# Closing the first 512 places of expert 0 before the last row tile is routed, and moving weight loads to the Sync queue

## The edit

The places 0 to 511 of expert 0 (`HEAD` = 4 tiles) are closed once five row tiles are routed: `keep_head` raises the running count of expert 0 to 512 at least, so that rows of the last row tile go behind them, and expert 0 has at least 5 tiles. The four tables are loaded in the steps 20 to 23 of the last row tile and the first rows are gathered at step 26. The products of tiles 0, 1 and 2 are written out, with the routing of the last row tile between their parts; tile 3 runs with the reading of the tile starts inside it. All later tiles follow in loops, unrolled over the experts. The tile starts are read once by each engine, all nine of them, instead of two for each expert. The table in SBUF holds all tiles, and Sync loads the places without waiting for a free slot. Sync, not ScalarE, issues the loads of the weights. In each tile the rows of the next tile are turned later, between the two halves of the down product, and TensorE starts an expert when half of its low weights are ready.

```diff
-    AHEAD = 4
+    HEAD = 4
+    MOST_TILES = N // SLOTS + E2 + HEAD
...
+            if t == NT - 1 and 20 <= s < 20 + HEAD:
+                if s == 20:
+                    sp.wait_ge(scattered[0], 16 * SUB * (NT // 2))
+                    sp.wait_ge(scattered[1], 16 * SUB * (NT // 2 - 1))
+                head_slots(sp, s - 20)
...
-        scatter(NT - 1)
+            if t == NT - 1 and s == 26:
+                for rows_out in xs_out:
+                    pool.wait_ge(rows_out, 16 * (NS - SUB) // 2)
+                pool.wait_ge(xs_zero, 16 * (1 + SUB))
+                gather(pool, 0)
+        gather_next(pool, 1)
+        for g in range(2):
+            gather_next(pool, g + 2)
+            if g:
+                scatter(NT - 1)
+            scatter_rows(pool, g)
+        gather_next(pool, 4)
+        scatter_rows(pool, 2)
...
                 top_high(s - 12)
-        nc.scalar.activation(sqx[:, 0:1], taub[:, 0:1], ACT.Sqrt).then_inc(warm_ok, 1)
-        for j in range(SUB):
-            last_squares(j)
+            if t == NT - 1 and s == SPT - 1:
+                high_x(act, 0)
+
+        row_half(act, 0, 0)
+        last_squares(0)
+        high_half(act, 0, 0)
+        row_half(act, 0, 1)
+        last_squares(1)
+        high_half(act, 0, 1)
+        last_squares(2)
+        high_x(act, 1)
+        last_squares(3)
         x_root(NT - 1)
+        row_half(act, 1, 0)
         exponent(NT - 1)
+        high_half(act, 1, 0)
+        row_half(act, 1, 1)
+        high_half(act, 1, 1)
+        high_x(act, 2)
         top_scalar(act)
...
+        def keep_head():
+            dve.wait_ge(r_slot, NT - 1)
+            nc.vector.tensor_scalar(run[:, 0:1], run[:, 0:1], float(HEAD * SLOTS), None, ALU.max).then_inc(head_ok, 1)
...
+            chain(nc.vector.tensor_scalar(cum0[:, 0:1], cum0[:, 0:1], float(HEAD + 1), None, ALU.max))
...
-        for j in range(SUB - 1):
-            last_row(j)
+        last_row(0)
+        low_half(dve, 0, 0)
+        last_row(1)
+        low_half(dve, 0, 1)
+        last_row(2)
+        low_x(dve, 1)
+        gated(dve, 0)
         floor_of_squares(NT - 1)
-        last_row(SUB - 1)
+        last_row(3)
         choices(NT - 1)
+        low_half(dve, 1, 0)
         places(NT - 1)
+        low_half(dve, 1, 1)
+        low_x(dve, 2)
+        gated(dve, 1)
...
+        def beside_first(place):
+            if place == "up 1 begun":
+                pe.wait_ge(dr_ok, KM * NT * E1)
+                route_rows(NT - 1, 0)
+            if place == "up 1 done":
+                route_rows(NT - 1, 1)
+            if place == "down 0 done":
+                pe.wait_ge(last_copy, 2)
+            if place == "x turned":
+                route_rows(NT - 1, 2)
+            if place == "down 1 done":
+                route_rows(NT - 1, 3)
+
+        def beside_second(place):
+            if place == "up 1 done":
+                ranks(NT - 1)
+
+        tile_products(pe, 0, 0, beside_first)
+        tile_products(pe, 1, 0, beside_second)
+        tile_products(pe, 2, 0)
...
+        first = first_tiles(sp)
+
+        def load_tile(g, row):
+            sp.dma_start(tab[:, bass.ds(g, 1), :].squeeze(1), table[bass.ds(row, SLOTS), :]).then_inc(tab_in, 16)
             wait_apart(sp, passed["sp"], tab_in, 16 * (g + 1))
 
-        with sp.Fori(0, E2) as e:
-            start, end = first_tile(sp, e), first_tile(sp, e + 1)
-            with sp.Fori(start, end) as g:
-                load_slots(g, nc.s_assert_within(
-                    e * N + (g - start) * SLOTS, 0, E2 * N - SLOTS,
+        def load_slots(e):
+            with sp.Fori(first[e] if e else HEAD, first[e + 1]) as g:
+                load_tile(g, nc.s_assert_within(
+                    e * N + (g - first[e]) * SLOTS if e else g * SLOTS, 0, E2 * N - SLOTS,
                     skip_runtime_bounds_check_because="an expert's tiles end at or below N / SLOTS"))
-        last = first_tile(sp, E2)
+
+        def load_raw(e):
+            for f in range(NF):
+                sp.wait_ge(w2_ok, NF * (e - 2) + f + 1)
+                sp.dma_start(rawT[:, f, :], w_top[e, f]).then_inc(rawT_in[f], 16)
+
+        load_slots(0)
+        load_slots(1)
+        for e in range(2, E2):
+            load_slots(e)
+            load_raw(e)
         for beyond in range(2):
-            load_slots(last + beyond, 0)
-        wait_apart(sp, passed["sp"], out_ok, last * 16)
-        wait_apart(sp, passed["sp"], gathered, last * 16 + 32)
+            load_tile(first[E2] + beyond, 0)
...
+        def weight_high(e, f):
+            act.wait_ge(rawT_in[f], 16 * (e + 1))
+            nc.scalar.activation(wh[e % 2][:, f, :], rawT[:, f, :], ACT.Copy).then_inc(wh2_ok, 1)
+
+        def weights_tile(g, e):
+            for f in range(2):
+                weight_high(e, f)
+            row_half(act, g, 0)
+            weight_high(e, 2)
+            high_half(act, g, 0)
+            row_half(act, g, 1)
+            weight_high(e, 3)
+            high_half(act, g, 1)
+            high_x(act, g + 1)
+            for f in range(4, NF):
+                weight_high(e, f)
+
+        def plain_tile(g):
+            row_half(act, g, 0)
+            high_half(act, g, 0)
+            row_half(act, g, 1)
+            high_half(act, g, 1)
+            high_x(act, g + 1)
+
+        plain_tile(2)
+        weights_tile(3, 1)
         act.wait_ge(r_start, 1)
-        act.sem_inc(c_y, 1)
-        split_x(0)
-        top_experts(expert)(act)
+        first = first_tiles(act)
+        with act.Fori(HEAD, first[1]) as g:
+            plain_tile(g)
+        for e in range(1, E2):
+            if e + 1 < E2:
+                act.wait_ge(c_y, first[e])
+                weights_tile(first[e], e + 1)
+            else:
+                plain_tile(first[e])
+            with act.If(first[e + 1] - first[e] - 1):
+                with act.Fori(first[e] + 1, first[e + 1]) as g:
+                    plain_tile(g)
...
+    def tile_products(pe, g, e, beside=alone):
+        par = e % 2
+        pe.wait_ge(g_ok, g + 1)
+        for kk in range(KM):
+            for part in range(3):
+                last = up_product(0, par, kk, part)
+        last.then_inc(c_s1, 1)
+        beside("up 0 done")
+        if e:
+            pe.wait_ge(w2_ok, NF * e)
+        for step in range(3 * KM):
+            if step == 5:
+                beside("up 1 begun")
+                turn_rows(pe, g, 0)
+            last = up_product(1, par, *divmod(step, 3))
+        last.then_inc(c_s1, 1)
+        beside("up 1 done")
+        if not isinstance(g, int) or g:
+            pe.wait_ge(yo_ok, g)
+        down_high(pe, g, 0, par)
+        turn_rows(pe, g, 1)
+        down_low(pe, g, 0, par)
+        beside("down 0 done")
+        turn_x(pe, g + 1)
+        beside("x turned")
+        down_high(pe, g, 1, par)
+        down_low(pe, g, 1, par).then_inc(c_y, 1)
+        beside("down 1 done")
...
+        first = []
+
+        def beside_last(place):
+            if place == "up 0 done":
+                pe.wait_ge(r_start, 1)
+                first.extend(first_tiles(pe))
+
+        tile_products(pe, 3, 0, beside_last)
+        with pe.Fori(HEAD, first[1]) as g:
+            tile_products(pe, g, 0)
+        for e in range(1, E2):
+            pe.wait_ge(w2_ok, NF * e - FH)
+            with pe.Fori(first[e], first[e + 1]) as g:
+                tile_products(pe, g, e)
```

More of the change, by code:

```diff
@@ L85, in program @@
     starts = sb(keep, "starts", [P, 16], I32)
-    tab = sb(keep, "tab", [P, AHEAD, 2])
+    tab = sb(keep, "tab", [P, MOST_TILES + 2, 2])
     idx_g, idx_s = sb(keep, "idx_g", [P, 1], I32), sb(keep, "idx_s", [P, 1], I32)
@@ L158, in program @@
     wide_y = [[by_pair(bank[i]) for i in pair] for pair in ((0, 1), (4, 5))]
-    ps_last = [bank[i][:, 0:DM] for i in (0, 1, 6, 7)]
+    ps_last = [bank[i][:, 0:DM] for i in (7, 6, 7, 7)]
     ps_rows, ps_l = bank_r[:, 0:DM], bank_r[:, DM:DM + SUB * E2]
@@ L365, in sync @@
             load_raw(n)
+        for j in range(SUB):
+            sp.dma_start(xs[(NT - 1) * P + j * ROWS:NT * P + j * ROWS, :], zrow[:, :]).then_inc(xs_zero, 16)
         move_x(0)
@@ L597, in last_squares @@
                 act.wait_ge(r_slot, NT - 1)
-                act.wait_ge(warm_ok, 1)
             act.wait_ge(r_sx, m)
@@ L849, in drain @@
                 dve.wait_ge(fill_out, 16)
-                dve.wait_ge(xs_zero, 16)
+                dve.wait_ge(xs_zero, 16 * (1 + SUB))
             if e == 1 and t:
@@ L936, in places @@
             dve.wait_ge(r_rank, t + 1)
+            if t == NT - 1:
+                dve.wait_ge(head_ok, 1)
             ranks = ps_rank.rearrange("p (s e) -> p s e", e=E2)
@@ L1028, in vector @@
                     places(t - 1)
+                    if t == NT - 1:
+                        keep_head()
             if t == NT - 1 and 12 <= s < 12 + NF:
                 top_low(s - 12)
+            if t == NT - 1 and s == SPT - 1:
+                low_x(dve, 0)
             if n == 5:
```

(217 more changed lines are left out.)

60 lines of the change are left out of this document (2 added, 58 removed).

## The program it belongs to

```python
x = attn(q, k, v, beta)            # 3072 rows of 384 features, delta-rule attention
# layer 1 ("soft"): all 4 experts of 1024 hidden features, for every row
p = domain_probs / (domain_probs.sum(-1, keepdims=True) + 1e-09)
out = zeros(3072, 384)
for e in range(4):
    out += p[:, e:e + 1] * (np.maximum(x @ w1[e], 0.0) @ w2[e])
x = out
# layer 2 ("top"): one of 8 experts for each row
xn = x / (norm(x) + 1e-06);  en = expert_emb / (norm(expert_emb) + 1e-06)
logits = xn @ en.T / tau
expert_idx = np.argmax(logits, axis=1)
gate_w = softmax(logits)[np.arange(N), expert_idx]
for e in range(8):
    mask = expert_idx == e
    out[mask] = gate_w[mask, None] * (np.maximum(x[mask] @ w1[e], 0.0) @ w2[e])
```

## The kernel as it stood

| | |
|---|---|
| time, median of 3 runs | 1398.42 us (1396.64 to 1398.91) |
| the profiled execution: time, span | 1398.25 us, 1396.5 us |
| busy, share of the span: PE, DVE, ACT, POOL | 92%, 51%, 37%, 41% |
| chain that ended last: PE, issue, DVE, DMA | 80%, 5%, 5%, 2% |
| `L1577 PE MATMUL` (first product of the down half), 8 a tile | x216 |

### Its profile

How to read it: one execution, slowest core, us unless ns; L and a number is a source line. 1 busy time by engine, 2 the same in 40 slices (tenths; PEclk the granted TensorE clock), 3 DMA queues, 4 the chain that set the end, 5 groups by cost and what they waited for, 6 DMA issues and landing times.

```text
span 1396.5 us, 30064 instructions
## 1 busy us (share of the span) xinstructions
PE 1291.6 (92%) x12132; PEld 1077.8 (77%) x12133; DVE 706.7 (51%) x1148; ACT 511.8 (37%) x878; POOL 572.2 (41%) x624
## 2 busy tenths in 40 slices
PE   5779999999999999999999999999993799899987
PEld 5758888877878877888778878887783687787876
DVE  8736564467545684546645475224623334524442
ACT  2313442344323442344323443334431334424432
POOL 2373334934367433754349343444441222222222
PEclk7789999999999999999999999999996899999999
DMA  7162225523345234533253332353440313613310
GB/s 252 28 204 90 75 77 152 185 70 76 115 120 183 83 70 145 169 111 70 76 140 110 93 79 86 113 194 107 98 159 23 119 39 122 210 40 122 129 32 28
DMA packets 68731, 153.54 MB, mean 110 GB/s; under 512 B 12241, under 2 KB 28024, under 8 KB 67208
## 3 DMA queue, kind: packets, MB, share of 16 engines
q1 hardware_dynamic: 56488, 121.37, 29.6%
q10 hardware_dynamic: 7776, 20.06, 4.1%
q0 software_dynamic: 4352, 10.45, 2.6%
HBM read 139.59 MB, written 10.49 MB: 107 GB/s over the span
## 4 chain that ended last, share of the span: by engine, by line
PE 80%; issue 5%; DVE 5%; DMA 2%; ACT 1%; POOL 1%; ACTq 1%; SPq 0%; DVEq 0%; POOLq 0%
PE bank L1265 10%; PE bank L1252 9%; PE bank L1254 8%; PE bank L1253 8%; PE bank L1267 8%; PE bank L1266 8%; PE bank L1562 7%; PE bank L1577 3%; PE bank L1578 2%; PE bank L1584 2%; PE bank L1570 2%; PE bank L1220 2%; DVE wl L1511 2%; PE bank L1179 2%; PE bank L1116 1%
## 5 line engine op out<-in xcount | busy, mean ns | idle before, releaser
L453 POOL TENSOR_TENSOR wsl<-raw,wsh 128x768 fp32r<-128x768 f32 x134 | 247.1, 1845 | 446.9 <-ACT wsh L571 446.8
L831 DVE SCALAR_TENSOR_TENSOR hl<-bank,hh 128x512 fp32r<-128x512 f32 x192 | 132.4, 690 | 414.6 <-ACT hh L575 414.2
L575 ACT ACTIVATE hh<-bank 128x512 fp32r<-128x512 f32 x192 | 114.7, 597 | 576.2 <-PE bank L1254 576.0
L1265 PE MATMUL bank<-hh,wsh 128*128 128x512 f32 x576 | 236.7, 411 | 2.3 <-DVE tmp L861 1.7
L1252 PE MATMUL bank<-xhl,wsh 128*128 128x512 f32 x576 | 225.6, 392 | 10.8 <-DVE wsl L836 8.9
L1267 PE MATMUL bank<-hl,wsh 128*128 128x512 f32 x576 | 226.3, 393 | 0.0
L1266 PE MATMUL bank<-hh,wsl 128*128 128x512 f32 x576 | 226.2, 393 | 0.0
L1253 PE MATMUL bank<-xhl,wsh 128*128 128x512 f32 x576 | 225.0, 391 | 0.9 <-issue 0.9
L1254 PE MATMUL bank<-xhl,wsl 128*128 128x512 f32 x576 | 225.0, 391 | 0.0
L571 ACT ACTIVATE wsh<-raw 128x768 fp32r<-128x768 f32 x192 | 160.8, 838 | 24.7 <-DMA raw<-in_w_soft 24.6
L1252 PEld LDWEIGHTS bank<-xhl,wsh 128*128 128x128 f32 x576 | 108.7, 189 | 34.4 <-DVE wsl L836 9.3
(11 more groups left out here) (209 smaller groups left out, 1957.7 us busy)
## 6 DMA issues: line engine op xcount, KB each, us to landing
raw<-in_w_soft SPq DMA_DIRECT2D x192, 384.0 KB, 3.1
rawT<-in_w_top ACTq DMA_DIRECT2D x48, 384.0 KB, 5.2
QP<-in_q SPq DMA_DIRECT2D x12, 512.0 KB
pb<-p_scratch SPq DMA_DIRECT2D x24, 256.0 KB, 3.8
rawT<-in_w_top SPq DMA_DIRECT2D x16, 384.0 KB, 7.1
kT<-in_k SPq DMA_DIRECT2D x5, 1024.0 KB, 7.7
vN<-in_vn SPq DMA_DIRECT2D x6, 768.0 KB, 8.0
kN<-in_kn SPq DMA_DIRECT2D x6, 768.0 KB, 8.9
```

The lines of the kernel that those rows point to most:

```text
L453: nc.gpsimd.tensor_tensor(wsl[:, n % WB, :], raw[:, n % RB, :], f32(wsh[:, n % WB, :]), ALU.subtract).then_inc(wlp_ok, 1)
L575: nc.scalar.activation(hh[:, n % 2, :], ps_h[n % 2][:, :], ACT.Relu).then_inc(hi_ok, 1)
L831: nc.vector.scalar_tensor_tensor(out=hl[:, n % 2, :], in0=ps_h[n % 2][:, :], scalar=0.0, in1=f32(hh[:, n % 2, :]), op0=ALU.max, op1=ALU.su ...
L1265: nc.tensor.matmul(o, wsh[:, w, cols], hh[:, n % 2, :], start=(f == 0), stop=False)
```

## On the chip

Run time went down by 3.9%.

The changed kernel took 1343.84 us in the median of 4 runs (1342.45 to 1348.20), the kernel before 1398.66 us beside it (1396.64 to 1400.60): a ratio of 0.9613, 95% interval 0.9586 to 0.9641, or 55 us less. Measured twice more, on other chips, the ratio was 0.9599 (0.957 to 0.963) and 0.9580 (0.955 to 0.961). The prediction was 1357 us, 1343 to 1371.

A forecast was written before the change was run, and what follows sets the result against it. TensorE was taken to idle between the layers, then set the pace. From 1398.4, 27 us off by expert 0 and 14 us at expert changes and weight splits gave about 1357 us, 1343 to 1371 for 8 in 10.

The forecast's parts named there:

- Four tiles beside routing and scatter: Between the layers: three tiles beside routing, a fourth beside scatter and table load; expert 0 ends near 1117, gain 27 us.
- About 8 us of waits: In expert 0's five tiles: about 8 us added for waits, the nine reads in a row among them.
- the late routing chain: In expert 0: routing comes later than before, threaded through two engines' tile work, and tile 4 must wait for it.
- Expert 0 might need an extra tile: Expert 0, cut at 512, needs one more tile, 9.8 us; part of the slower outcome near 1405 us.
- Of 26 us lost to expert changes and weight splits, some 14 come back: Behind expert 0: loads by Sync, starts read once and half-ready weights take away some 14 of 26 us.
- The plain pace of 9.81 us: Top layer: TensorE sets the pace at 9.81 us a plain tile, 216 us for the 22 tiles behind expert 0.
- the other side: Extra tile, tile 4 waiting over 20 us and delayed weights give about 1405 us; slower by over 0.2%: chance 0.02.
- Sync's serial queue: Weight loads: issuing them in series delays every expert's weights by 3 us or so; part of the 1405 us outcome.

## Review

### Why the prediction was right, and where it was short

The kernel became 55 us faster (1398.7 to 1343.8, ratio 0.961), and the gain has two parts of nearly equal size. First, TensorE no longer stands idle between the layers: its first product of expert 0 starts 0.2 us behind the last of the soft layer, not 34.9 us, and expert 1 begins 62.0 us behind the soft layer's last eviction instead of 91.2. Second, behind expert 0 the same 22 tiles take 214.8 us instead of 242.1. The largest single cause there is that ScalarE no longer waits for VectorE in order to issue weight loads: moved to Sync alone in the old kernel, these loads gave 14.0 us behind expert 0 (18.0 us in the time), and given back to ScalarE in the new kernel they cost 9.9 us there (15.1 us in the time).

The prediction was 1357 us with 1343 to 1371; the measured 1343.8 lies just inside the fast end of that range. It had added up gains of 27 and 14 us, 41 in all; the profiles show 29.2 and 27.3, 56.5 in all. Step by step:

- **Four tiles beside routing and scatter, and expert 0 ended by about 1117 instead of 1144.4, a gain of 27 us: right.** Counted from the soft layer it was 29.2 us. With the routing put back ahead of the tiles, 13.3 us of it were lost. The other 15.9 us are left as a difference: the overlap with the scatter, the table load and the gather, with about 3.9 us of weight loads and 0.7 us of pace in them.
- **About 8 us of waits in it: right in size, less so in kind.** From the last soft product to expert 1 the sum gave 62 us, and it took 60.7. But the prediction named the late routing chain and tile 4, and said that the nine reads were among these waits without a price for them. Measured, the reads were the largest: TensorE stood 3.1 us in tile 3, with products up to 0.43 us apart instead of 0.23 behind it, while the gather, a low half and an evicted half in tile 4 cost 0.6 to 1.0 us each. And Sync reads nine starts too, ahead of tile 4's places: with TensorE's reads spread over the experts, it waited 6.1 us for tile 4's rows instead.
- **Expert 0 might need an extra tile: it did not.** The products counted 27 tiles both times. This hangs on the input: expert 0 had five tiles here anyway, and five is the least that the changed kernel takes.
- **Of 26 us lost to expert changes and weight splits, some 14 come back: the term that was sized too low.** 24.3 us of them came back, and the other 3.0 of the 27.3 us are pace (below). The cause was named rightly: the loads by Sync, put into the old kernel alone, gave 14.0 us behind expert 0 (and 3.9 within it), which is the whole of the predicted sum. The half-ready weights and the starts read once were in the same 14 us and so had nothing left. With the loads moved alone, 7.5 us above the plain pace were left in the two tiles around the last border (expert 6 has one tile only, so expert 7's weights are split late), and 4.6 us at all other borders. In the changed kernel these are 1.7 us and none. Of the first, 4.9 us are the start with half of the low weights, since waiting for all of them again cost that much. Of the second, 1.4 us are the starts: with two of them read at every expert again, the tiles behind expert 0 took 216.2 us instead of 214.8. The other 3 us or so were not taken apart; the order in which the weights are split also changed.
- **The plain pace of 9.81 us was taken as fixed: wrong by 3 us in 22 tiles.** Turning the next rows between the halves of the down product fills the 0.31 us in which TensorE waited for ScalarE's second high half, and a tile is 0.14 us shorter: 9.67 us, and 9.83 with the turn moved back, 3.4 us in the 22 tiles and 4.6 in the time.
- **Nothing on the other side came about.** Expert 0 needed no more tiles, tile 4 waited for 1 us, and Sync's serial queue was in time as it was. It was near the limit, though: once TensorE's and Sync's reads were moved and the holes ahead were closed, ScalarE waited 5.9 us for expert 2's weights.

A wait could cost more than its length: in the old kernel's expert 1 TensorE stood 1.8 us behind ScalarE, and about 2 us later its products ran 0.32 us apart instead of 0.18, at a granted clock of 0.63 over 1160 to 1164 us; with levels of 0.50 and 1.00 that is the lower one for some three quarters of the window. By the Trainium skill, "TensorE: Matmul & The Clock Gate", Part 1, the clock gate sets one of two rates and none between. The spacings agree, since 0.32 and 0.18 are nearly two to one. But not every such wait did it: another of 1.83 us in the same profile (ending at 1217.80) left the clock at 1.00, and so did two of 1.67 and 2.40 us with the loads given back to ScalarE in the new kernel.

What stays open: some 3 us at the borders, how the 15.9 us ahead of expert 1 divide, when a wait of about 2 us lowers the clock, and the soft layer's end, which moved by 8 us between profiles of kernels with the same steps there.

### What to carry to other kernels

When a layer must wait for a routing result, ask which of its work is already fixed: places that later rows cannot reach can be closed and worked on. The price is padding where the closed part is not full: this kernel takes at least five tiles for expert 0, which cost nothing here because it had five anyway, and would be up to four tiles too many if expert 0 had few rows (read from the code; no run shows it). Do not let an engine that evicts for TensorE issue loads that wait for another engine; give them to a queue with nothing else urgent, and then look at what stands ahead of them in that queue. After closing one hole follow the chain again: spreading the reads alone gave nothing that the profiles tell apart (275.8 us from the last soft eviction to the last result, against 276.3), since the weight loads of expert 2 then stood too late in Sync's order; with these eight loads put ahead of a few small ones it gave 6 us.

### What the runs showed of the hardware

- Nine register reads of the tile starts took TensorE 3.1 us and Sync about 5 us (1093.88 to 1098.8); two at an expert's border lengthened the tile by 0.2 to 0.5 us in the changed kernel, and TensorE stood 0.44 to 0.96 us at the borders of the old one. Why these differ was not tried.
- A wait of 3.1 us was followed by products up to 0.43 us apart instead of 0.23, one of 3.4 us by a window at a granted clock of 0.57, one of 1.83 us by a window of 0.63, and others of 1.67, 1.83 and 2.40 us by 1.00. The length of such a wait alone did not decide it.
- Loads of 8 x 384 KB issued in 4.0 us by Sync went with 409 GB/s of DMA traffic in the window 1115 to 1119; ScalarE could start on the first of them 4.2 us after its issue began (1111.72 to 1115.88), with the reads spread.
- The same soft layer, in the same program order, ended anywhere between 1051.9 and 1059.9 us in ten profiles; in one of the late ones TensorE waited 1.7 us near 555 us, with granted clocks of 0.71 and 0.61 in the two windows of 5 us from there. That this made it late is not shown.
